# Windowed attention in the rounds of an attention-and-two-layer kernel: computed by VectorE in 14 parts between the pairs, where GpSimd computed it

## The edit

In the rounds VectorE computes the attention. Its 14 operations are cut into eight parts by `ATTENTION_AT`, which stand before the steps 1 to 8 of a round: one operation each before the steps 1 and 2, two each before the steps 3 to 8. GpSimd has no work in the rounds; in the opening it does what it did. The turning of x stands behind nine pairs of the round instead of eight. A new semaphore `attn_ready` counts the attentions of the rounds, for the turning and for the load of the next window.

```diff
--- before.py
+++ after.py
@@ -29,6 +29,7 @@
 Step = namedtuple("Step", "what g n k j layer x acc use slot before after")
 PAIRS = 8
 OPENING_USES = 14
+ATTENTION_AT = {1: (0, 1), 2: (1, 2), 3: (2, 4), 4: (4, 6), 5: (6, 8), 6: (8, 10), 7: (10, 12), 8: (12, 14)}
 ROUND_USES = 18
 FIRST_N = 12
 WARM = 8
@@ -81,9 +82,9 @@
 
     n = FIRST_N + 16 * i
     steps = [pair(i + 1, n + p, p % 2, p + 4, RELU2) for p in range(4)]
-    steps += [pair(i, n + 4 + p, p % 2, p, GELU) for p in range(4)]
+    steps += [pair(i, n + 4 + p, p % 2, p, GELU) for p in range(5)]
     steps += [other("xT", i + 2, x=RELU2)]
-    steps += [pair(i, n + 8 + p, p % 2, p + 4, GELU) for p in range(3)]
+    steps += [pair(i, n + 9 + p, (p + 1) % 2, p + 5, GELU) for p in range(2)]
     steps += [other("fold", i + 1, acc=RELU2, after=n + 3), pair(i, n + 11, 1, 7, GELU)]
     steps += [other("split", i + 1, acc=RELU2)]
     steps += [pair(i + 2, n + 12 + p, p % 2, p, RELU2) for p in range(2)]
@@ -189,6 +190,7 @@
         attn_done = sem("attn_done")
         attn_dve = sem("attn_dve")
         attn_step = sem("attn_step")
+        attn_ready = sem("attn_ready")
         sum_step = sem("sum_step")
         slot_ready = sem("slot_ready")
         hidden_taken = sem("hidden_taken")
@@ -291,27 +293,35 @@
                                      w.to_broadcast([P, t1 - t0, H, G]), ALU.mult)
 
         STEPS = 2 * K - 1
-
-        def attention(eng, g, row0, t0, t1, step, before, done):
+        TURNED = [s.use + 1 for s in opening() if s.what == "xT"]
+
+        def attention(eng, g, row0, t0, t1, step, before, done, part=(0, 2 * K)):
 
 
             mine = slice(t0, t1)
             total_in = attn[:, mine, 0:D]
-            attention_mul(eng, g, 0, total_in, row0, t0, t1).then_inc(step, 1)
-            attention_mul(eng, g, 1, term[:, 1, mine, :], row0, t0, t1).then_inc(step, 1)
-            for k in range(1, K):
-                if k + 1 < K:
-                    if k >= 2:
-                        eng.wait_ge(step, before + 2 * k)
-                    attention_mul(eng, g, k + 1, term[:, (k + 1) % 2, mine, :], row0, t0, t1).then_inc(step, 1)
-                eng.wait_ge(step, before + 2 * k)
-                if k == K - 1:
-
+
+            def mul(k):
+                dst = term[:, k % 2, mine, :] if k else total_in
+                attention_mul(eng, g, k, dst, row0, t0, t1).then_inc(step, 1)
+
+            for m in range(*part):
+                k = m // 2
+                if m < 2:
+                    mul(m)
+                elif m == 2 * K - 2:
+
+                    eng.wait_ge(step, before + m)
                     eng.tensor_tensor(attn[:, mine, D:], attn[:, mine, P:D], term[:, k % 2, mine, P:D],
                                       ALU.add).then_inc(step, 1)
-                    eng.wait_ge(step, before + 2 * K - 1)
-                last = eng.tensor_tensor(total_in, total_in, term[:, k % 2, mine, :], ALU.add)
-                last.then_inc(done if k == K - 1 else step, 1)
+                elif m % 2 == 0:
+                    if k >= 2:
+                        eng.wait_ge(step, before + m)
+                    mul(k + 1)
+                else:
+                    eng.wait_ge(step, before + (m if m == 2 * K - 1 else m - 1))
+                    last = eng.tensor_tensor(total_in, total_in, term[:, k % 2, mine, :], ALU.add)
+                    last.then_inc(done if m == 2 * K - 1 else step, 1)
 
         def block_of(b):
             t0, t1 = BLOCK_T[b]
@@ -371,7 +381,7 @@
             sp.wait_ge(attn_done, 2)
             load_window(slice(FIRST, FIRST + (TG + PAD) * D))
             with sp.Fori(0, ROUNDS - 1) as i:
-                sp.wait_ge(attn_done, i + 3)
+                sp.wait_ge(attn_ready, i + 1)
                 load_window(bass.ds(i * (TG * D) + FIRST + TG * D, (TG + PAD) * D))
                 sp.wait_ge(out_ready, i + 2)
                 for r, b in ((1, 1), (1, 0), (0, 1), (0, 0)):
@@ -405,20 +415,12 @@
             attention(nc.gpsimd, 0, 0, TG - 1, TG, pool_step, 0, attn_done)
             for q in (0, 1):
                 lo_piece(q)
-            turned = [s.use + 1 for s in opening() if s.what == "xT"]
             pool.wait_ge(softmax_done, 2)
             pool.wait_ge(window_in, 16)
-            pool.wait_ge(slot_ready, turned[0])
+            pool.wait_ge(slot_ready, TURNED[0])
             attention(nc.gpsimd, 1, TG, 0, TG, pool_step, STEPS, attn_done)
             for q in BY_POOL[2:]:
                 lo_piece(q)
-            pool.wait_ge(slot_ready, turned[1])
-            with pool.Fori(0, ROUNDS) as i:
-                pool.wait_ge(softmax_done, i + 3)
-                pool.wait_ge(window_in, i * 16 + 32)
-
-                pool.wait_ge(slot_ready, i * ROUND_USES + (OPENING_USES - ROUND_USES + 8 + 1))
-                attention(nc.gpsimd, i + 2, 0, 0, TG, pool_step, i * STEPS + 2 * STEPS, attn_done)
 
         def hidden_of(s):
             return hidden[:, s.slot, :, :].rearrange("p a n -> p (a n)")
@@ -604,6 +606,14 @@
                     nc.vector.tensor_tensor(xt[HALF:P, X_REST, :], rest, xt[0:HALF, X_REST, :],
                                             ALU.subtract).then_inc(x2_ready, 1)
 
+            def attention_part(i, a, b):
+
+                if a == 0:
+                    dve.wait_ge(softmax_done, i + 3)
+                    dve.wait_ge(window_in, i * 16 + 32)
+                    dve.wait_ge(x1_copied, i + 2)
+                attention(nc.vector, i + 2, 0, 0, TG, attn_step, (i + 1) * STEPS, attn_ready, (a, b))
+
             softmax_start(0)
             quotients(0, 1)
 
@@ -624,7 +634,9 @@
                         softmax_start(SOFTMAX_AFTER[n])
             with dve.Fori(0, ROUNDS) as i:
                 quotients(i + 2, len(BLOCK_T))
-                for s in a_round(i):
+                for p, s in enumerate(a_round(i)):
+                    if p in ATTENTION_AT:
+                        attention_part(i, *ATTENTION_AT[p])
                     do(s)
             for s in closing(ROUNDS):
                 do(s)
@@ -766,9 +778,12 @@
                 rest(g_lo, low, 1, stop=end)
                 main_lo(high, 1, stop=end).then_inc(g_used, 1)
 
-            def x_turned(s):
-
-                pe.wait_ge(attn_done, s.g + 1)
+            def x_turned(s, opened):
+
+                if opened:
+                    pe.wait_ge(attn_done, s.g + 1)
+                else:
+                    pe.wait_ge(attn_ready, s.g - 1)
 
                 def turn(rows, half, part, t, is_transpose=True):
                     cols = slice((part * TG + t) * HALF, (part * TG + t + 1) * HALF)
@@ -813,7 +828,7 @@
                             hidden_product(s)
                     elif s.what == "xT":
                         wait_slot(s)
-                        x_turned(s)
+                        x_turned(s, opened)
                     elif s.what == "oT":
                         wait_slot(s)
                         out_turned(s)
```

## What the kernel has to compute

```python
def _attn_ref(x, weight_gen):                # x (2, 4096, 192), weight_gen (2, 4096, 8, 7)
    w = np.exp(weight_gen - np.max(weight_gen, axis=-1, keepdims=True))
    w = w / (np.sum(w, axis=-1, keepdims=True) + 1e-09)
    x_pad = np.concatenate([np.zeros((B, 6, D)), x], axis=1)
    idx = np.arange(S)[:, None] + np.arange(7)[None, :]
    x_unf = x_pad[:, idx, :].reshape(B, S, 7, 8, 24)
    return np.einsum('bshk,bskhg->bshg', w, x_unf).reshape(B, S, D)

x = attention output as (8192, 192)
r = np.maximum(x @ w_in, 0.0);  y = (r * r) @ w_out             # first layer, 192 -> 2048 -> 192
h = y @ w_in2;  out = (h / (1.0 + np.exp(-1.702 * h))) @ w_out2  # second layer
```

## Baseline

| what | value |
|---|---|
| time, median of 3 runs | 1219.61 us (1219.13 to 1219.69) |
| profiled execution: its own time, its span | 1219.6 us, 1217.8 us |
| granted TensorE clock, mean | 0.994 |
| busy: TensorE, its weight loads | 95%, 82% |
| busy: VectorE, ScalarE, GpSimd | 57%, 52%, 41% |
| chain that ended last: TensorE, GpSimd, "issue", VectorE, ScalarE | 50%, 21%, 18%, 6%, 3% |
| TensorE's wait for GpSimd's attention before it turns x (L775) | 10.6 us, 14 times |
| `g_lo` on VectorE (L572), 256 times | mean 1656 ns |
| GpSimd's multiplications into `term` (L290), 96 times | mean 2226 ns |
| GpSimd's additions into `attn` (L313), 96 times | mean 2166 ns |

### Its profile

The page is one execution under the profiler, slowest core; times in us unless marked ns, Lnnn a source line. Parts: engine busy times, 40 slices in busy tenths (PEclk is TensorE's granted clock), DMA queues, the critical chain, the costliest instruction groups (busy, mean ns, idle before and its releaser), DMA issues.

```text
span 1217.8 us, 25187 instructions
## 1 busy us (share of the span) xinstructions
PE 1154.4 (95%) x10252; PEld 1004.6 (82%) x10252; DVE 692.6 (57%) x595; ACT 634.7 (52%) x648; POOL 496.7 (41%) x249
## 2 busy tenths in 40 slices
PE   1689999999999999999999999999999999999997
PEld 1479888888988888887888888788897888889886
DVE  5888547483664747456473654747366474744422
ACT  1366454545545455554545555455555545555553
POOL 6866509063270815418072360906327081440000
PEclk9899999999999999999999999999999999999999
DMA  6230100000000000000000000000000000000000
GB/s 194 66 120 1 33 13 0 32 13 32 13 32 10 3 32 13 32 13 30 2 13 32 13 32 13 0 32 13 32 13 32 6 6 32 13 0 13 2 7 20
DMA packets 17412, 30.89 MB, mean 25 GB/s; under 512 B 1650, under 2 KB 14066, under 8 KB 17264
## 3 DMA queue, kind: packets, MB, share of 16 engines
q1 hardware_dynamic: 17392, 30.60, 8.6%
HBM read 24.30 MB, written 6.29 MB: 25 GB/s over the span
## 4 chain that ended last, share of the span: by engine, by line
PE 50%; POOL 21%; issue 18%; DVE 6%; ACT 3%; POOLq 1%; DVEq 0%; DMA 0%; ACTq 0%; SPq 0%
PE hidden L710 20%; POOL attn L313 16%; PE acc L721 10%; PE acc L729 9%; PE acc L725 5%; POOL term L290 3%; PE hidden L714 3%; POOL attn L310 2%; DVE g_hi L570 2%; ACT gate L454 1%; ACT first L450 1%; DVE g_lo L572 1%; PE hidden L775 1%; PE hidden L793 1%; DVE probs L557 0%
## 5 line engine op out<-in xcount | busy, mean ns | idle before, releaser
L710 PE MATMUL hidden<-xin,win 64*128 64x512 f32 x4064 | 681.8, 389 | 2.4 <-DVE xin L584 2.4
L572 DVE TENSOR_TENSOR g_lo<-gate,g_hi 128x1024 fp32r<-128x1024 f32 x256 | 423.0, 1656 | 327.4 <-ACT g_hi L461 323.0
L721 PE MATMUL acc<-g_hi,wout 64*128 64x512 f32 x2032 | 558.5, 391 | 16.8 <-DVE g_hi L570 6.7
L710 PEld LDWEIGHTS hidden<-xin,win 64*128 64x128 f32 x4064 | 506.0, 185 | 51.7 <-DVE xin L584 2.7
L721 PEld LDWEIGHTS acc<-g_hi,wout 64*128 64x128 f32 x2032 | 368.5, 185 | 59.2 <-DVE g_lo L572 29.0
L729 PE MATMUL acc<-g_lo,wout 64*128 64x512 f32 x1016 | 317.7, 392 | 0.0
L725 PE MATMUL acc<-g_lo,wout 64*128 64x512 f32 x1016 | 313.3, 388 | 0.0
L729 PE MATMUL acc<-g_hi,wout 64*128 64x512 f32 x1016 | 312.3, 387 | 0.0
L457 ACT ACTIVATE gate<-hidden 128x1024 f32<-128x1024 f32 x128 | 131.5, 1028 | 274.3 <-PE hidden L710 274.3
L450 ACT ACTIVATE first<-hidden 128x1024 f32<-128x1024 f32 x128 | 131.4, 1027 | 239.1 <-PE hidden L710 234.4
L290 POOL TENSOR_TENSOR attn<-window,probs 128x768 f32<-128x768 f32 (+1 forms) x16 | 24.3, 1516 | 556.1 <-DVE probs L557 550.4
(11 more groups left out here) (68 smaller groups left out, 356.4 us busy)
## 6 DMA issues: line engine op xcount, KB each, us to landing
window<-x SPq DMA_DIRECT2D x14, 960.0 KB, 4.8
out<-work SPq DMA_DIRECT2D x64, 96.0 KB, 2.3
work<-moe_w_out SPq DMA_DIRECT2D x8, 384.0 KB, 3.4
work<-moe_w_in SPq DMA_DIRECT2D x4, 512.0 KB, 6.3
work<-moe_w_in SPq DMA_DIRECT2D x8, 256.0 KB, 4.0
probs<-weight_gen SPq DMA_DIRECT2D x1, 1568.0 KB, 15.0
window<-x SPq DMA_DIRECT2D x2, 384.0 KB, 11.9
window<-x SPq DMA_DIRECT2D x2, 283.5 KB
```

Of the source, the lines that this page charges most:

```text
L572: nc.vector.tensor_tensor(g_lo[:, s.k, :], gate[:, s.k, :], g_hi[:, s.k, :], ALU.subtract).then_inc(g_ready, 1)
L710: return nc.tensor.matmul(hidden[:, s.slot, chunk, :], w[rows, wi, odd if chunk else even], xt[rows, xi, :], start=start, stop=stop)
L721: return nc.tensor.matmul(acc[b.acc][:, 0, :], wo[rows, 2 * b.j + c, wcols], g_hi[rows, b.k, c * N:(c + 1) * N], start=start, stop=False)
```

## Timing with the edit

Faster: a run takes 2.4% less time than it did.

| | time, median | ratio to the kernel before, 95% interval |
|---|---|---|
| before | 1219.37 us (1218.82 to 1219.69, 4 runs) | 1 |
| after | 1189.45 us (1188.04 to 1190.59, 4 runs) | 0.9755 (0.9738 to 0.9771) |

The change makes the kernel 29.9 us faster. The time forecast was 1194.5 us in a range of 1188 to 1204 us, so the measured one lies inside, near its lower end. The profiled execution has a span of 1188.0 us and a mean granted clock of 0.989; before it was 1217.8 us and 0.994.

What follows compares the result with a forecast made beforehand. The prediction took TensorE to bound the rounds, busy 95% of the span. 14 rounds times 1.6 to 1.95 us, likeliest 1.8, took 25 us off 1219.6: 1194.5 us, range 1188 to 1204.

Steps and rivals of the forecast that it cites:

- TensorE's wait before it turns x: At the turning of x: TensorE waits 0.8 us (weight load 1.2) for GpSimd's last addition; the change should end this.
- VectorE slowed by GpSimd: While GpSimd computes, the subtraction takes 2.75 us against 1.23; weight loads wait 1.4 us for g_lo; the change should end this.
- The 14 operations on VectorE fit its idle time: In the rounds: 0.96 us each, at most two (1.9 us) before a pair, in idle 2.35 or 3.08 us; no pair delayed.
- The feared case: On VectorE: broadcast operations or dependent waits take 1.5 us each, some 1 us more a round, 1233 us; slower had 0.03.
- The turning one pair later: At the turning of x: the last part ends about when the ninth pair does; 0 to 0.3 us of waiting may stay.
- the time regained per round: In each of 14 rounds: 1.6 to 1.95 us, likeliest 1.8, together 25 us off 1219.6 us.
- the round without losses: On TensorE: 16 pairs are 69.0 us, two turnings add 0.75 and 0.50; about 70.3 us, 70.5 with small gaps.

## Review

### Why the prediction was right

The main cause: GpSimd's attention cost TensorE 2.09 us in each of 14 rounds, in two ways of about the same size, and the attention on VectorE costs nothing. A round went from 72.42 to 70.33 us; 14 x 2.09 = 29.3 us of the 29.9 us measured.

- **TensorE's wait before it turns x.** The prediction read 0.8 us of waiting for GpSimd's last addition (1.2 us at the weight load) and took it as recoverable. With x turned one pair later and nothing else changed, the kernel took 1205.82 us (0.9882 of before, 0.9864 to 0.9900) and a round 71.38 us: the wait was worth 1.04 us a round. Right.

- **VectorE slowed by GpSimd.** The prediction said that `g_lo`, at 2.75 us instead of 1.23 beside GpSimd's work, comes too late for the weight loads. The trace bears it out: while GpSimd computes, a `g_lo` of 2.76 us ends at 557.29 us, and the weight load that waits for it starts at 557.34 us. In the kernel with the turning alone moved, 1.05 us a round stayed lost, with the 39 waits for `g_lo` untouched (18.6 us in 13 rounds); in the changed kernel there are none. That GpSimd's operations do this by themselves was shown without any dependence between the engines: with the attention of the rounds left out and GpSimd silent the kernel took 1189.11 us, and with 13 additions on GpSimd that nobody reads or waits for it took 1228.10 us. Right.

- **Where that slowing costs time.** The same 13 additions that nobody reads, started some four pairs later, gave 1191.47 us. `g_lo` was then nearly as slow on average (1593 ns, against 1712 ns with the early additions), but a second-layer pair has little else on VectorE and stays under the 4.31 us in which TensorE does a pair. Beside the attention a first-layer pair took VectorE 4.71 us, beside the early additions 5.04 us, both over 4.31, and there the loss arises. The late additions also slowed VectorE less in all: `g_lo` and `g_hi` together took 86 us more than with GpSimd silent, against 198 us with the early ones. That alone doesn't explain it, for 43% of the slowing brought 2% of the loss (0.04 against 2.6 us a round).

- **The 14 operations on VectorE fit its idle time.** The prediction had 0.96 us for one and 1.9 us for two in gaps of 2.35 and 3.08 us. They took 0.95 us, and left 0.62 and 1.34 us idle. The kernel that leaves the attention out of its rounds altogether spends 983.95 us in 13 rounds and the sixteen pairs behind them, the changed kernel 983.95 us: the added work is free. The feared case, 1.5 us for an operation with a broadcast operand, did not arise: in the rounds multiplications and additions have the same mean, 952 to 953 ns.

- **The turning one pair later** was taken for just enough, with 0 to 0.3 us of waiting left. It was enough, with no wait: the last part ends 0.31 us before TensorE issues the turning. With x turned after eight pairs again the changed kernel took 1279.74 us; with the attention's parts one step earlier as well, 1191.82 us. So the later turning gains nothing by itself; it keeps the distance from the last part.

- **The step of the sum that was mis-sized** is the time regained per round: 1.6 to 1.95 us, likeliest 1.8, where it measured 2.09. The prediction put the round without losses at 70.5 us by adding 0.2 us for gaps around the turnings, and then took less than the whole difference, for a wait that might stay. The 2.09 us lie outside the 1.6 to 1.95 us that it gave for this term; only the wider range of the whole time took them in. The round measured 70.33 us, no wait stayed, and the turning of x after a wait had itself been slower (0.75 us in the chain, then 0.50 us). 14 x 0.29 us is 4 us of the 5 us by which the forecast was too high.

The Trainium skill, in "SBUF — State Buffer", section "Who interferes with whom", says that a VectorE instruction with two inputs in SBUF (the on-chip memory that both engines work on) contends with a GpSimd instruction that reads SBUF. It also says that a cast can enter a mode in which it contends with GpSimd, and that there the one that issues second is blocked for the whole instruction of the first. The traces agree: beside GpSimd's two-input operations `g_lo` (two SBUF inputs) went from 1.23 to 2.75 us and `g_hi` (a cast) from 0.69 to 2.03 us, and the engines took turns operation by operation. In the kernel before, `g_hi` ended 0.55 us behind the GpSimd operation during which it had started (626.92 and 626.37 us), and the `g_lo` after it 1.08 us behind the next one (629.70 and 628.62 us), each a little less than the operation takes alone. An operation with only one input in SBUF, the other in PSUM (the memory that the matmuls write; the low part of x), kept its 0.68 us in the middle of the late unrelated additions.

### What to carry to other kernels

Moving work from GpSimd to VectorE can be free although VectorE is the busier engine: with the work goes the time that each of the two engines stood behind the other, and here VectorE's busy time rose by 7.9 us for some 180 us of added operations. Judge a slowed helper engine against the time of one step of the engine that bounds (here TensorE): with both at work, compare VectorE's time for a pair (4.71 us) with TensorE's (4.31 us), stretch by stretch, and where the work must stay on GpSimd put it beside the steps in which VectorE has room. Between the last piece of such spread work and its first reader keep a distance, and check that the piece ends before the reader, not behind it: one pair less cost 90 us, where the waits alone amount to 55.6 us.

### What was not expected of the hardware

- **A wait of 3.98 us halved TensorE's clock for what followed.** In the changed kernel with x turned too early, the granted clock was 1.00 (2.4 GHz) before the wait (588 to 600 us), 0.50, the 1.2 GHz level, for some 6.8 us behind it, and then 1.00 again; behind the turnings one round earlier and one round later it was low for some 3.4 us. Over the span its mean was 0.964, against 0.989 in the changed kernel. The waits sum to 55.6 us, but the kernel lost 1279.74 - 1189.45 = 90.3 us. The round with 6.8 us at half clock lost 3.1 us beyond its wait (77.40 - 70.33 - 3.98), the one with 3.4 us lost 1.8 us (76.11 - 70.33 - 3.98): about half of the time at the low level each. After a wait of 0.76 us before the turning in the kernel before, the clock stayed at 1.00. The Trainium skill, in "TensorE: Matmul & The Clock Gate", section "Why this matters for your kernels", warns that idle gaps between bursts of matmuls bring the throughput down behind them; what came behind the long wait agrees with it; behind the short one the trace shows no such drop.

- **The two engines lock into a common step.** In the kernel before, VectorE's pairs (4.71 us) kept pace with two of GpSimd's operations (4.73 us); beside the 13 early additions that nobody reads it was 5.04 us for both. VectorE's own work in a pair is 0.69 + 1.23 = 1.92 us; the other 2.8 to 3.1 us it stood behind GpSimd. GpSimd is slowed as well: the same addition takes it 1.83 us with VectorE idle (at 572.59 us in the kernel before) and 2.29 us beside `g_lo` and `g_hi`.

- **A wait at the weight loads costs less than it shows.** 18.6 us of waits for `g_lo` in 13 rounds were worth 13.7 us, and 15.4 us of waits for the attention were worth 1010.94 - 997.61 = 13.3 us, as found by taking away first the one wait and then the other.
